# Carried attention products on four quarters of the array, outputs over two banks, and a last block stored in two transfers

**Trace summary.** How to read it: one execution, slowest core, us unless ns; L and a number is a source line. 1 busy time by engine, 2 the same in 40 slices (tenths; PEclk the granted TensorE clock), 3 DMA queues, 4 the chain that set the end, 5 groups by cost and what they waited for, 6 DMA issues and landing times.

```text
span 805.5 us, 14814 instructions
## 1 busy us (share of the span) xinstructions
PE 794.0 (99%) x4992; PEld 778.3 (97%) x4992; DVE 707.8 (88%) x1071; ACT 401.8 (50%) x778; POOL 666.0 (83%) x696
## 2 busy tenths in 40 slices
PE   8999999999999999999999999999999999999996
PEld 8889999999999999999999999999999999999996
DVE  4799878888888867985999999999999999999985
ACT  3486553333333334674555555555555555555550
POOL 3899996968787868977988988988988988898933
PEclk9999999999999999999999999999999999999999
DMA  9812011901001011212787678568669559658557
GB/s 343 320 65 79 9 45 27 28 27 53 27 29 51 27 53 45 75 79 84 184 152 160 149 151 165 122 133 199 147 135 181 125 117 219 139 115 170 115 148 156
DMA packets 30168, 93.63 MB, mean 116 GB/s; under 512 B 8720, under 2 KB 12944, under 8 KB 29968
## 3 DMA queue, kind: packets, MB, share of 16 engines
q0 software_dynamic: 8864, 44.04, 29.0%
q1 hardware_dynamic: 20944, 48.00, 21.1%
q10 hardware_dynamic: 288, 0.65, 0.2%
HBM read 43.91 MB, written 48.78 MB: 115 GB/s over the span
## 4 chain that ended last, share of the span: by engine, by line
PE 89%; DVE 4%; POOL 2%; DMA 2%; issue 1%; ACT 1%; SPq 1%; DVEq 0%
PE bank L840 29%; PE bank L842 29%; PE bank L841 29%; DMA ring<-qkv 2%; POOL w_lo L562 1%; DVE probs L1443 1%; PE bank L819 1%; DVE x_lo L374 0%; DVE x_all L1463 0%; PE bank L769 0%; POOL wd_raw L573 0%; PE bank L789 0%; DVE wd_raw L1542 0%; DVE x_all L1434 0%; DVE x_sum L370 0%
## 5 line engine op out<-in xcount | busy, mean ns | idle before, releaser
L840 PE MATMUL bank<-x_hi,w_hi 128*128 128x384 f32 x784 | 263.1, 336 | 0.6 <-DVE x_lo L374 0.4
L842 PE MATMUL bank<-x_lo,w_hi 128*128 128x384 f32 x784 | 262.1, 334 | 0.0
L841 PE MATMUL bank<-x_hi,w_lo 128*128 128x384 f32 x784 | 261.9, 334 | 0.0
L840 PE MATMUL bank<-h_hi,wd_hi 128*128 128x384 f32 x626 | 211.4, 338 | 1.9 <-DVE x_all L1652 0.6
L841 PE MATMUL bank<-h_hi,wd_lo 128*128 128x384 f32 x626 | 209.4, 335 | 0.0
L842 PE MATMUL bank<-h_lo,wd_hi 128*128 128x384 f32 x626 | 209.4, 335 | 0.0
L562 POOL TENSOR_TENSOR w_lo<-w_raw,w_hi 128x256 fp32r<-128x256 f32 x196 | 174.4, 909 | 10.3 <-ACT w_hi L1036 2.6
L840 PEld LDWEIGHTS bank<-x_hi,w_hi 128*128 128x128 f32 x784 | 147.2, 188 | 2.5 <-issue 1.9
L841 PEld LDWEIGHTS bank<-x_hi,w_lo 128*128 128x128 f32 x784 | 147.2, 188 | 0.3
L842 PEld LDWEIGHTS bank<-x_lo,w_hi 128*128 128x128 f32 x784 | 147.2, 188 | 0.0
L1177 ACT ACTIVATE x_all<-bank 128x384 f32<-128x384 f32 x232 | 113.8, 493 | 66.5 <-PE bank L842 58.1
(11 more groups left out here) (101 smaller groups left out, 992.1 us busy)
## 6 DMA issues: line engine op xcount, KB each, us to landing
out_t<-x_all POOLq DMA_DIRECT2D x54, 768.0 KB, 9.3
w_raw<-wu SPq DMA_DIRECT2D x28, 512.0 KB, 4.3
ring<-qkv SPq DMA_DIRECT2D x23, 512.0 KB, 9.4
wd_raw<-wd SPq DMA_DIRECT2D x22, 512.0 KB, 3.5
p_row<-p_rows SPq DMA_DIRECT2D x16, 192.0 KB, 7.9
out_t<-x_all SPq DMA_DIRECT2D x4, 768.0 KB, 3.3
result<-out_t SPq DMA_DIRECT2D x1, 1536.0 KB, 6.7
out_t<-x_all POOLq DMA_DIRECT2D x4, 384.0 KB, 7.7
```

What stands on the lines that cost most here:

```text
L840: pe.matmul(dst, s_hi, m_hi, start=first, stop=False, skip_group_check=True)
L841: pe.matmul(dst, s_lo, m_hi, start=False, stop=False, skip_group_check=True)
L842: return pe.matmul(dst, s_hi, m_lo, start=False, stop=last, skip_group_check=True)
```

**Starting point.**

- median of 3 runs: 808.19 us (808.04 to 808.37)
- profiled execution, its time: 807.63 us
- profiled execution, its span: 805.5 us
- TensorE busy: 794.0 us (99%)
- VectorE busy: 707.8 us (88%)
- GpSimd busy: 666.0 us (83%)
- ScalarE busy: 401.8 us (50%)
- 0 to about 53 us: attention steps
- 800 to 805.5 us: last transfers; no engine computes

**Task.**

```python
for t in range(S):
    state = gamma[None, :, None, None] * state + np.einsum('bhd,bhe->bhde', k[:, :, t], v[:, :, t])
    y[:, :, t] = scale * np.einsum('bhd,bhde->bhe', q[:, :, t], state)
...
x = _moe_ref(x=attn_out, **moe_kwargs)       # 1536 x 512, d_ff 1536
return _moe2_ref(x=x, **moe2_kwargs)         # 4 experts, d_ff 1024
```

**Patch.** In every second pair of heads (r odd), keys and queries of the two heads lie in swapped halves of the partitions, and the state with them. The outputs of a step are in a tile of two banks, pairs with r even in one and with r odd in the other; both banks belong to every step. The wait for `y_taken` stands before every step but the first and asks for the step just before. `scale_y` reads both banks. The last unit of the first half of the tokens is added by two transfers, as the units before it, instead of four.

```diff
+def row_half(r, b):
+    return b ^ (r % 2)
+
+def y_cols(r):
+    return slice(CH * (r // 2), CH * (r // 2) + CH)
...
-        bank = [... nc.psum_tensor(f"bank{i}", [P, 512], F32) for i in range(8)]
+        bank = [... for i in range(4)]
+        y_pair = ctx.enter_context(nc.psum_tensor("y_pair", [P, 2, 512], F32))
+        bank += [y_pair[:, i, :] for i in range(2)]
+        bank += [... for i in range(6, 8)]
...
             for half in range(2):
-                sp.wait_ge(added[0][half], 16 * F2)
+                sp.wait_ge(added[0][half], 16 * (F2 - 1))
...
-                if f < F2 - 1:
-                    pool.wait_ge(posted, down_first(q) + (14 if half else 10))
-                    nc.gpsimd.dma_start(out_t[j][:, c, :, :], x_all[j][:, c, :, :], accum_op=ALU.add,
-                                        max_dma_last_dim=6 * KB).then_inc(added[j][half], 16)
-                    return
-                for a, parts in QUADRANTS[half]:
-                    pool.wait_ge(posted, down_first(q) + parts)
-                    nc.gpsimd.dma_start(out_t[j][:, c, a, :], x_all[j][:, c, a, :], accum_op=ALU.add).then_inc(added[j][half], 16)
+                pool.wait_ge(posted, down_first(q) + (14 if half else 10))
+                nc.gpsimd.dma_start(out_t[j][:, c, :, :], x_all[j][:, c, :, :], accum_op=ALU.add,
+                                    max_dma_last_dim=6 * KB).then_inc(added[j][half], 16)
...
             def outputs(n):
-                y = bank[4 + n % 2]
                 carried = n >= B
+                if n:
+                    pe.wait_ge(y_taken, n)
                 if carried:
-                    pe.wait_ge(y_taken, n - 1)
                     pe.wait_ge(state_copied, n - 1)
                     for r in range(PAIRS):
                         for b in range(2):
-                            rows, cols = slice(DH * b, DH * b + DH), slice(CH * r, CH * r + CH)
-                            pe.matmul(y[rows, cols], state[rows, n % 2, DH * r:DH * r + DH],
-                                      ring[rows, n % RING, 1, cols], start=r == 0, stop=False, skip_group_check=True)
+                            cols, to, at_rows = slice(CH * r, CH * r + CH), y_cols(r), slice(DH * b, DH * b + DH)
+                            rows = slice(DH * row_half(r, b), DH * row_half(r, b) + DH)
+                            pe.matmul(y_pair[at_rows, r % 2, to], state[rows, n % 2, DH * r:DH * r + DH],
+                                      ring[rows, n % RING, 1, cols], start=r < 2, stop=False, skip_group_check=True)
...
-                        mm = pe.matmul(y[DH * b:DH * b + DH, CH * r:CH * r + CH], ring[:, n % RING, 3, DH * h:DH * h + DH],
-                                       probs[:, n % 2, 512 * b + CH * r:512 * b + CH * r + CH], start=not carried, stop=True,
-                                       skip_group_check=True)
+                        p = 512 * row_half(r, b) + CH * r
+                        mm = pe.matmul(y_pair[DH * b:DH * b + DH, r % 2, y_cols(r)], ring[:, n % RING, 3, DH * h:DH * h + DH],
+                                       probs[:, n % 2, p:p + CH], start=not carried, stop=True, skip_group_check=True)
...
             def states(n):
-                        h = 2 * r + a
+                        h = 2 * r + row_half(r, a)
...
             def scale_y(n):
-                nc.vector.tensor_tensor(x_all[j][:, :, a, c], bank[4 + n % 2][:, :].rearrange("p (r t) -> p r t", r=KT),
-                                        decay.rearrange("p (r t) -> p r t", r=KT), ALU.mult).then_inc(y_taken, 1)
+                y = y_pair[:, :, 0:2 * CH].rearrange("p u (v t) -> p v u t", v=2)
+                nc.vector.tensor_tensor(x_all[j][:, :, a, c].rearrange("p (v u) t -> p v u t", v=2), y,
+                                        decay.rearrange("p (v u t) -> p v u t", v=2, u=2), ALU.mult).then_inc(y_taken, 1)
```

More of the change, by code:

```diff
@@ L98 @@
 FINAL = (2, 2, 2, 2, 2, 4, 0)
-QUADRANTS = (((1, 8), (0, 10)), ((1, 12), (0, 14)))
 LIGHT = [(d, a) for a in (1, 0) for d in range(KT)]
+def row_half(r, b):
+    return b ^ (r % 2)
+def y_cols(r):
+    return slice(CH * (r // 2), CH * (r // 2) + CH)
 def last_unit(c):
@@ L271, in build @@
         p_norm = put("p_norm", [P, NE * NSTEP])
-        bank = [ctx.enter_context(nc.psum_tensor(f"bank{i}", [P, 512], F32)) for i in range(8)]
+        bank = [ctx.enter_context(nc.psum_tensor(f"bank{i}", [P, 512], F32)) for i in range(4)]
+        y_pair = ctx.enter_context(nc.psum_tensor("y_pair", [P, 2, 512], F32))
+        bank += [y_pair[:, i, :] for i in range(2)]
+        bank += [ctx.enter_context(nc.psum_tensor(f"bank{i}", [P, 512], F32)) for i in range(6, 8)]
         keys_in = [sem(f"keys_in{i}") for i in range(RING)]
@@ L1961, in heads_first @@
     def heads_first(a):
-        a = np.asarray(a).reshape(B, PAIRS, 2, NCH, CH, DH)
+        a = np.array(a).reshape(B, PAIRS, 2, NCH, CH, DH)
+        a[:, 1::2] = a[:, 1::2, ::-1].copy()
         return a.transpose(3, 0, 2, 5, 1, 4).reshape(NSTEP, P, DM)
```

**Outcome.** The kernel needs nearly the same time, 0.37% more.

The changed kernel takes 811.32 us (median of 4 runs, 810.95 to 812.61) against 808.14 us of the kernel before on the same chip: 1.0037 times, with a 95% interval of 1.0025 to 1.005, so about 3.2 us slower. The profiled execution took 811.37 us, with a span of 809.4 us.

A forecast was written before the change was run, and what follows sets the result against it. The prediction took TensorE to bound nearly the whole kernel, with VectorE just as full in the attention stage. It summed 808.2 + 3.0 (attention stage) - 1.2 (end of the kernel) = 810.0 us, range 806.5 to 812.3.

The forecast's parts named there:

- Main cause: Attention stage: both banks belong to every step, so step n's carried products wait until VectorE has scaled step n-1.
- The gain of the four quarters: Attention steps: sixteen carried matmuls take 0.5 to 0.6 us instead of 1.09, about 0.5 us for each of ten steps.
- The attention stage: Whole attention stage: new waits for VectorE's scaling, less gains from quicker carried products, make it 3.0 us longer.
- the last step: Step 11 of the attention: starts only after VectorE scales step 10 (53.06 to 53.74), ending near 55.4, 2.6 us later.
- VectorE itself falls behind: Attention after step 6, where VectorE has long sums between: waits of the same kind cost VectorE about 0.9 us.
- early gains: First attention steps: what they gain is taken off VectorE's loss of about 0.9 us; given no size of its own.
- The tail: Kernel's end: two transfers of larger packets instead of four free the DMA engines earlier for last stores, 1.2 us gained.

**Why the prediction was right.**

The predicted slowdown came, by 3.2 us where 1.8 were forecast (811.3 us against 810.0, inside the range). The forecast was a loss of 3.0 us in the attention stage less a gain of 1.2 us at the end; the loss came, the gain was not found.

**Main cause: right.** The changed kernel is slower because the outputs of a step need both banks, so that TensorE may begin a step only when VectorE has scaled the one before, and VectorE comes to that late, behind its sums and normalisations. Three such waits take 2.11, 2.11 and 1.67 us of TensorE, and the feed-forward starts 3.9 us later. With this wait alone put into the kernel before, the kernel took 812.5 us against 808.3, and the feed-forward started 5.8 us later. With VectorE's long work shortened in both kernels, the change made the start 0.8 us earlier instead of 3.9 us later. The Trainium skill ("PSUM — Partial Sum Buffer", section "PSUM bank collisions raise a hardware error") states that two engines may not use one bank in the same partitions at once, whatever columns they touch, which is why the next step can't be written into the free columns of the two banks; no run here shows that.

**The gain of the four quarters: nearly right.** In the changed kernel the carried products work on four quarters of TensorE's array at a time instead of two. Sixteen carried matmuls were forecast to take 0.5 to 0.6 us and took 0.67 instead of 1.09, a saving of 0.42 us a step. About half of that reached the end of the stage: the feed-forward started 1.9 us earlier in the changed kernel than with the wait alone, where the nine savings from the fourth step on would make 3.8 us. A saving is lost where TensorE waits for VectorE anyway.

**The attention stage: right, with parts mis-sized and one left out.** The prediction put the stage at 3.0 us: 2.6 us from the last step, where the carried products can't start before VectorE has scaled the step before, and about 0.9 us by which VectorE itself falls behind, less early gains. The last step's carried products started 4.6 us later (55.02 for 50.43), since VectorE's scaling before it came 1.23 us later than before (54.29 for 53.06), behind waits of 1.00 and 0.86 us for TensorE in the eighth step. That is more than the 0.9 us forecast for it, from which early gains were still to go off. The prediction has no term for the lower clock after the first wait, which made sixteen products take 1.98 us instead of 1.09 and cost TensorE 1.58 us in all. An estimated 0.4 us of that reached the next step, whose carried products began at 39.95: VectorE's scaling before them ended at 39.50, and 0.06 us pass between the two at the three waits, so they could not have begun before about 39.56. The feed-forward then started 3.9 us late. By 75 us TensorE was 3.2 us late. In the kernel before it had waited there for VectorE too, and those waits fell away; this is the longest of them:

```profile
74.64 0.41 PE L840 MATMUL bank<-x_hi,w_hi 128*128 128x384 f32 x1 [0.40 <-DVE x_lo L374]
```

An operation of VectorE that comes back all through the kernel stays 3.2 to 3.3 us late from 71 to 388 us: TensorE is busy for 99% of the span, and nothing gives the time back. So the 3.0 us came close to what was left, partly by luck, since the stage lost 3.9 us and waits that the prediction did not count gave 0.7 back. That 3.2 us is also the difference between the medians is not to be read too closely: with the wait alone the same operation was 5.1 to 5.3 us late, and the medians differ by 4.2.

**The tail: wrong.** The step "the DMA engines are full at the end, so fewer and larger packets free them for the last stores, 1.2 us" was not borne out. With the two transfers alone the kernel took 808.17 us against 808.32, a ratio of 0.9995 (0.9986 to 1.0005): 1.2 us lie just outside, a smaller gain is not excluded. The accumulating queue's packets fell to a third (1161 to 385 in the last 31 us), its share of the engines' time only from 41.2% to 38.8%. The engines did become free of them earlier: the queue's last packet came 3.4 us before that of the stores in the changed kernel and 0.4 us before it in the kernel before. But what ends the kernel is the last store, which can only be issued after VectorE's last operation, and the last two stores landed 4.2 to 5.1 us after their issue with four transfers (three traces) and 4.1 to 4.8 us with two (three traces), so little of the freed time reached them. From the end of VectorE's last operation to the end of the span there were 4.6 to 5.6 us in all six traces (5.6, 5.2 and 4.6 us with four transfers, 5.2, 4.8 and 4.6 us with two).

**What the two traces alone would mislead to.** The spans differ by 3.9 us, the medians by 3.2. From 388 to 403 us the changed kernel falls behind by another 0.85 us, where seven subtractions on GpSimd take 7.71 us instead of 6.89 and TensorE waits 1.06 us instead of 0.18 for the weights behind them. The kernel with only its last transfers changed, which does the same work up to there, falls behind by the same amount at this place, and so does the one with the wait alone. Later the changed kernel loses another half microsecond in small steps, the one with only its last transfers changed 0.4 us. The profiled execution of the kernel before (807.63 us) was one of the quicker ones of a kernel whose runs spread from 807.2 to 810.0 us; none of this is put down to the change.

**What to carry to other kernels.**

A change that makes one engine's work quicker by taking both halves of a double buffer turns two engines that ran a step apart into a chain: before counting the saving, look in the timeline for the longest work that the other engine puts between two steps, because the first engine now waits for that. On an engine that is hardly ever idle afterwards, most of such a wait is still there at the end (3.2 of 3.9 us here). And a difference between two traces of under 1 us is to be compared with the spread of the unchanged kernel's runs, or with a kernel that leaves the place unchanged, before it gets a cause.

**What the runs showed of the hardware that was not expected.**

TensorE's granted clock fell after one of two equal waits. In the changed kernel, after a wait of 2.11 us that ended at 33.74 us, the mean granted clock was 0.57 from 34 to 38 us, and sixteen products took 1.98 us instead of 1.09; after the second wait of 2.11 us, ended at 48.48, the granted clock was 1.00 and the next groups took 0.67 and 1.09 us, their full speed. In the first wait itself the clock still read 1.00; it fell only when TensorE was at work again (0.82 on average from 33.7 to 34.2 us, 0.50 from 34.2 to 37.4). With the wait alone it was the same: after 1.68 us of waiting that ended at 34.33 the groups took 1.87 and 1.94 us, after 1.68 us that ended at 49.99 they took 1.09. The Trainium skill ("TensorE: Matmul & The Clock Gate", "Part 1: The HAM clock gate") states that the clock has two levels, 1.2 and 2.4 GHz, by how busy TensorE has lately been; the trace agrees with the levels, and in this case the length of the wait alone did not decide. Why the two places differ was not settled. One difference stands in the rows: the DMA engines were full after the wait at the first place (1.02 of their time from 34 to 38 us) and idle after it at the second (0.01 from 48.5 to 52); whether that has to do with it was not tested. The slow stretch cost 1.58 us of TensorE's time in the changed kernel, most of which lay under VectorE's 4.10 us of weight sums in any case.

The same seven subtractions of GpSimd had one of two lengths. These are the rows of the kernel before and of the changed one, with VectorE's operation beside their start:

```profile
379.50 6.89 POOL L562 TENSOR_TENSOR w_lo<-w_raw,w_hi 128x256 fp32r<-128x256 f32 x7
380.22 1.13 DVE L1623 TENSOR_TENSOR h_raw<-h_raw 128x384 f32<-128x384 f32 x1
...
382.83 7.71 POOL L573 TENSOR_TENSOR w_lo<-w_raw,w_hi 128x256 fp32r<-128x256 f32 x7
383.54 0.55 DVE L1631 TENSOR_TENSOR h_raw<-h_raw 128x384 f32<-128x384 f32 x1
```

In all six traces the two go together: 6.89 and 6.91 us where VectorE's operation took 1.13 and 1.14 us, and 7.71 or 7.72 us in the four where it took 0.55 us. What makes the one or the other happen was not tested.

VectorE's time did not follow the number of columns in the weight sums. Four of them took 4.10 us on 256 columns and still 3.43 and 3.02 us on 8 columns, up to 1.08 us for one, where one step of a refinement on 8 columns took 0.16 us. Why was not tested either.
